# Two-layer transformer tail on one core: where the first layer's weights are loaded, and how many query and key buffers there are

## The chip, the core and the metric

The kernel runs on one core of a Trainium2 chip. The metric is the device time of one launch in microseconds (us), and the median of several runs is quoted. A core has a matrix engine (PE), a vector engine (DVE), a scalar engine (ACT), a general engine (POOL) and a queue engine (SP) which here issues every transfer from HBM. Each engine works through its own instructions in the order in which they are written; engines wait for each other by semaphores. A transfer that SP issues lands some microseconds later and then raises its semaphore, but while SP itself waits for a semaphore, nothing that stands behind that wait is issued.

## What is computed

```python
# q, k, v: 2 batches x 8 heads x 768 positions x 64; n_sink = 4, window = 128
scores = scale * np.matmul(q, k.transpose(0, 1, 3, 2))
keep = (pos[None, :] < n_sink) | ((rel >= 0) & (rel < window))
a = softmax(np.where(keep, scores, -1e9))
x = heads_together(np.matmul(a, v))            # 1536 tokens x 512
x = square(maximum(x @ moe_w_in, 0)) @ moe_w_out        # d_ff 2048
h = x @ moe2_w_in                              # d_ff 1024
out = layernorm(h * softmax(h)) * g_ln @ moe2_w_out
```

Everything is float32. The kernel multiplies the two layers' matrices as two float32r parts, high and low (`_hi`, `_lo`), in three products.

## The kernel before

**Attention.** The 16 heads are worked off as 8 pairs p = 0 to 7. A pair is split in three groups m = 0, 1, 2. On PE, one group of one pair is: transposes of the probabilities (`turn_units`, L1465), the product with the values (`weigh`, L1512, one group behind), and then the scores of the group that lies four groups ahead (`score_group`, L1447). So group 0 of pair p + 2 is scored at the end of pair p, and groups 1 and 2 of pair p + 1 within pair p. DVE masks the scores and takes row maxima (L1001), ACT takes the exponentials (L642), POOL scales the rows (L580), and ACT and DVE each copy half of the transposed probabilities (`copy_turned`, L651 and L1020). A score piece may only be written when DVE has masked the piece two before it.

**Loads in attention.** Queries and keys of a pair (`load_qk`, L435 and L436, 384 and 408 KB) go to one of two buffers, p % 2; values (`load_v`, L441 to L449, ten transfers) to one of two as well. The first layer's weights `w1_in` and `w1_out` (4 MB each) come in eight parts of 512 KB + 512 KB (`load_w1`, L472 and L473); a part waits until the part before it has landed. One part is 2 of the 16 chunks of the inner dimension. SP's order for pair p is: wait until pair p - 1's scores are done, load q and k of pair p + 1, wait until pair p - 2 has been weighed (`pv_done`), load v of pair p, load part p of the weights. Part 1 stands before that loop, part 8 behind it. After attention (`x_ready`) the second layer's output weights follow (`w2_out`, 2 MB, L506), then a ring of `w1_out` chunks for the later token tiles (L514).

**Preparing the first weights.** `w_in_first` splits chunks 0 and 1 of `w1_in`: ACT copies the high parts (L689), DVE subtracts them for the low parts (L1107). It stands at the end of pair 0 on both engines, and ACT waits for part 1 there.

**Layer 1, first token tile.** The PE work for chunk j is `hidden` (L1570, 12 matmuls) and `project` (L1588, 12 matmuls); chunks 0 and 1 of `hidden` are mixed into the last pair. On ACT, `chunk` takes relu and square of the hidden values (L699, L704), copies the high part of `w1_out` chunk j (L706) and of `w1_in` chunk j + 2 (L689); DVE makes the low parts (L1116 to L1121, L1107). Before the first `chunk`, ACT waits for all eight parts of both weights:

```python
act.wait_ge(w1_in_sem, 16 * W1_PARTS)
act.wait_ge(w1_out_sem, 16 * W1_PARTS)
chunk(0, 0, 0, 2)
```

After the first tile the layer goes on with products of sums (L1638), then comes layer 2 (L1612, L1647, L1664).

Of the kernel before, what the change touches and what calls it, by code (L numbers as in the profile page):

```python
# [30 lines left out]
W1_PART = D_FF1 // P // W1_PARTS  # L31
FC1 = D_FF1 // P
# [21 lines left out]
def build(nc, q_t, k_t, v, limits_in_dram, w1_in, w1_out, w2_in, w2_out, g_ln, out):  # L54
# [41 lines left out]
    q_sb = att.take("q_sb", [P, 2, SEQ])  # L96
    k_sb = att.take("k_sb", [P, 2, QB // 2, BAND])
# [207 lines left out]
    qk_in = [sem("qk_in_even"), sem("qk_in_odd")]  # L305
# [121 lines left out]
    with block as block:  # L427

        @block.sync
        def _(sp):  # L430
            sp.dma_start(limits_raw[:, :], limits_in_dram.broadcast_to([P, 4])).then_inc(limits_in, 16)

            def load_qk(p):
                b = p % 2
                sp.dma_start(q_sb[:, b, :], q_t[2 * p:2 * p + 2, :, :].rearrange("a d s -> (a d) s")).then_inc(qk_in[b], 16)  # L435
                sp.dma_start(k_sb[:, b, :, :], k_t[2 * p:2 * p + 2, :, :, :].rearrange("a d g s -> (a d) g s")).then_inc(qk_in[b], 16)  # L436
# [24 lines left out]
            load_qk(1)  # L461
# [13 lines left out]
            def banded_loads():  # L475

                sp.wait_ge(scores_done, NP)
                load_qk(2)
                load_w1(1)
                for p in range(2, PAIRS):  # L480
                    if p < LAST:
                        sp.wait_ge(scores_done, NP * p)
                        load_qk(p + 1)
                    sp.wait_ge(pv_done, 2 * (p - 1))
                    load_v(p)
                    load_w1(p)
                load_w1(W1_PARTS)

            def general_loads():
                load_w1(1)  # L490
                for p in range(2, PAIRS):
                    sp.wait_ge(gen_out, 2 * QB * (p - 1))
                    load_qk(p)
                    load_v(p)
                    load_w1(p)
                load_w1(W1_PARTS)
# [9 lines left out]
            sp.dma_start(w2_out_raw[:, :, :], w2_out).then_inc(w2_out_sem, 16)  # L506

# [127 lines left out]
        def _(act):  # L635
# [22 lines left out]
            def banded_attention():  # L658
                for i in range(QB):
                    exp_block(0, i)  # L660
                for p in range(PAIRS):
                    for m in range(NG):
                        copy_turned(p, m)
                        if p < LAST:
                            exp_block(p + 1, 2 * m)
                        if m == 0 and p > 0:
                            x_high(p - 1, 1)
                        if m == 2:
                            x_high(p, 0)
                        if p < LAST:  # L670
                            exp_block(p + 1, 2 * m + 1)
                    if p == 0:
                        w_in_first(1)
                act.wait_ge(w1_in_sem, 16 * W1_PARTS)
                act.wait_ge(w1_out_sem, 16 * W1_PARTS)
# [3 lines left out]
            def general_attention():  # L679
# [4 lines left out]
                w_in_first(W1_PARTS)  # L684


            def w_in_high(n, j):

                nc.scalar.activation(w1_in_hi[:, n % 2, :, :], w1_in_raw[:, j, :, :] if isinstance(j, int) else w1_in_raw[:, bass.ds(j, 1), :, :].rearrange("p a c f -> p (a c) f"), ACT.Copy).then_inc(w1_in_hi_done, 1)  # L689

            def w_in_first(parts):
                act.wait_ge(w1_in_sem, 16 * parts)
# [3 lines left out]
            def chunk(t, j, u, ahead):  # L696
# [7 lines left out]
                nc.scalar.activation(act_sq[:, u, :], ps[:, H_BANK + u, :], ACT.Square).then_inc(sq_done, 1)  # L704
                src = w1_out_raw[:, j, :] if isinstance(j, int) else w1_out_raw[:, bass.ds(j, 1), :].rearrange("p a f -> p (a f)")
# [11 lines left out]
            with act.Else():  # L717
                general_attention()
                act.wait_ge(x_ready, 1)
                act.wait_ge(w1_out_sem, 16 * W1_PARTS)  # L720
# [234 lines left out]
        def _(dve):  # L955
# [72 lines left out]
            def banded_attention():  # L1028
# [5 lines left out]
                for p in range(PAIRS):  # L1034
# [12 lines left out]
                    if p == 0:  # L1047
# [377 lines left out]
        def _(pe):  # L1425
# [3 lines left out]
            def score_group(p, k):  # L1429

                b = p % 2
                for n in GROUPS[k]:
# [3 lines left out]
                    if n == (1 if p == 0 else 0):  # L1436
                        pe.wait_ge(qk_in[b], 16 * QK_LOADS * (p // 2 + 1))
# [347 lines left out]
```

## Time and profile before

| | us |
|---|---|
| median of 3 runs (478.81 to 480.22) | 479.18 |
| the profiled execution | 483.13 |
| its span, first to last instruction | 481.3 |
| attention, up to the last weigh of pair 7 | about 91 |
| layer 1, first tile of tokens, up to the first sum product | about 91 to 177 |

PE is busy 96% of the span. The views that are read below: the *page* gives busy time, share of the span and instructions of each engine. A *timeline* row gives start and duration in us, engine, line, operation, tiles written and read, and in brackets how long the engine had been idle before and who released it. A row of the *stretches* view gives the stretch, its length, the busy time of PE, PE's weight loads, DVE, ACT and POOL (with instructions in brackets), the clock that was granted to PE (1.00 is 2.4 GHz, 0.50 is 1.2 GHz), the busy share of the DMA engines and GB/s. A row of the *chain* gives start, duration and what the chain went through there; a DMA in it reaches from its issue to its landing. SPq rows are issues of transfers by SP.

### The profile page before, as it was taken

The page shows a single profiled execution, that of the slowest core. Times are in us where ns is not written, and L with a number is a line of the kernel's source. Part 1 is how long each engine was busy: PE and PEld are TensorE (multiplying, and loading weights), DVE is VectorE, ACT ScalarE, POOL GpSimd, SP SyncE. Part 2 cuts the span into 40 slices and gives each one's busy share as a digit, 9 for nine tenths or more (in the row PEclk, how much of TensorE's full clock was granted, in tenths as well). Part 3 has the DMA queues.
Part 4 walks back from the last instruction along what each step waited for, and adds up shares of the span by engine and source line. Part 5 has one row for each costly group of instructions (what it writes and reads, how often), then busy time and mean ns, then how long its engine had stood idle before and what let it go on. Part 6 is the DMA issues. An engine that isn't in the chain of part 4 may idle for free.

```text
span 481.3 us, 8578 instructions
## 1 busy us (share of the span) xinstructions
PE 462.0 (96%) x3250; PEld 377.3 (78%) x3250; DVE 325.5 (68%) x790; ACT 293.2 (61%) x624; POOL 86.4 (18%) x95
## 2 busy tenths in 40 slices
PE   6889888899999999999999999999999999999997
PEld 4668677678888887888888888888888888888875
DVE  6668777344568865776655856997669595958471
ACT  4859887425776554776756677765265556454541
POOL 4625565002433000000000200043203030000000
PEclk9959999989999999999999999999999999999999
DMA  6575986440000200111011033431000101010011
GB/s 210 165 248 160 335 277 190 155 177 0 0 1 0 58 29 23 30 36 45 25 42 44 22 132 114 139 96 48 0 0 1 44 1 44 1 44 23 22 44 44
DMA packets 20218, 36.94 MB, mean 77 GB/s; under 512 B 4944, under 2 KB 9296, under 8 KB 20048
## 3 DMA queue, kind: packets, MB, share of 16 engines
q1 hardware_dynamic: 20176, 36.39, 23.5%
q8 instruction: 25, 0.41, 0.3%
q14 instruction: 17, 0.14, 0.1%
HBM read 33.23 MB, written 3.15 MB: 76 GB/s over the span
## 4 chain that ended last, share of the span: by engine, by line
PE 78%; SPq 8%; DMA 6%; DVE 4%; ACT 1%; issue 1%; ACTq 0%
PE ps L1588 27%; PE ps L1638 15%; PE ps L1664 13%; PE ps L1612 10%; PE ps L1570 8%; DMA k_sb<-in_k_t 3%; DMA w_out_raw<-in_w_out 2%; PE ps L1647 2%; SPq L449 2%; SPq L448 1%; PE ps L1447 1%; DMA w_in_raw<-in_w_in 1%; SPq L441 1%; PE ps L1512 1%; SPq L446 1%
## 5 line engine op out<-in xcount | busy, mean ns | idle before, releaser
L1588 PE MATMUL ps<-act_hi,w_out_hi 128*128 128x512 f32 x192 | 74.7, 389 | 0.0
L1588 PE MATMUL ps<-act_hi,w_out_lo 128*128 128x512 f32 x192 | 74.7, 389 | 0.0
L1588 PE MATMUL ps<-act_lo,w_out_hi 128*128 128x512 f32 x192 | 74.7, 389 | 0.0
L642 ACT ACTIVATE probs<-probs,neg_max 128x208 f32<-128x208 f32 (+2 forms) x96 | 43.2, 454 | 7.7 <-DVE neg_max L1001 7.7
L580 POOL TENSOR_TENSOR probs<-probs,row_inv 128x416 f32<-128x416 f32 (+2 forms) x48 | 40.5, 865 | 36.5 <-DVE row_inv L1014 36.5
L1447 PE MATMUL ps<-k_sb,q_sb 64*64 64x128 f32 (+4 forms) x640 | 33.4, 316 | 10.4 <-DMA k_sb<-in_k_t 5.7
L1588 PEld LDWEIGHTS ps<-act_lo,w_out_hi 128*128 128x128 f32 x192 | 36.0, 188 | 7.5
L1588 PEld LDWEIGHTS ps<-act_hi,w_out_lo 128*128 128x128 f32 x192 | 36.0, 188 | 7.5
L1588 PEld LDWEIGHTS ps<-act_hi,w_out_hi 128*128 128x128 f32 x192 | 36.1, 188 | 7.4
L790 ACT ACTIVATE e_snaps_home<-e_snaps_home 128x512 f32<-128x512 f32 x32 | 20.1, 628 | 35.4 <-DVE e_snaps_home L1232 35.4
L1664 PE MATMUL ps<-w_out_hi,ln_hi 128*128 128x512 f32 x96 | 38.3, 399 | 0.1
L1664 PE MATMUL ps<-w_out_hi,ln_lo_sb 128*128 128x512 f32 x96 | 37.5, 391 | 0.0
L1664 PE MATMUL ps<-w_out_lo,ln_hi 128*128 128x512 f32 x96 | 37.4, 390 | 0.0
L1447 PEld LDWEIGHTS ps<-k_sb,q_sb 64*64 64x64 f32 x640 | 22.6, 154 | 17.4 <-DMA k_sb<-in_k_t 6.8
L1116 DVE CAST act_hi<-act_sq 128x512 fp32r<-128x512 f32 x16 | 6.8, 428 | 32.3 <-ACT act_sq L704 29.1
L895 ACT ACTIVATE expo<-neg_h,ff_negmax 128x1024 f32<-128x1024 f32 x12 | 13.8, 1152 | 24.1 <-DVE ff_negmax L1344 24.0
L1570 PE MATMUL ps<-x_hi,w_in_hi 128*128 128x512 f32 x64 | 26.1, 407 | 2.4 <-DVE w_in_lo L1107 2.4
L1337 DVE CUSTOM_DVE_ANT_0 neg_h<-ps,snaps 128x512 f32<-128x512 f32 x18 | 12.2, 684 | 21.2 <-PE ps L1612 21.2
L608 POOL TENSOR_TENSOR w_out_lo<-w_out_raw,w_out_hi 128x512 fp32r<-128x512 f32 x8 | 17.3, 2160 | 51.5 <-ACT w_out_hi L747 51.5
L699 ACT ACTIVATE ps<-ps 128x512 f32<-128x512 f32 x16 | 9.3, 582 | 27.6 <-PE ps L1570 23.9
L1570 PE MATMUL ps<-x_lo,w_in_hi 128*128 128x512 f32 x64 | 25.4, 397 | 0.0
L1570 PE MATMUL ps<-x_hi,w_in_lo 128*128 128x512 f32 x64 | 25.4, 397 | 0.0
(190 smaller groups left out, 1156.4 us busy)
## 6 DMA issues: line engine op xcount, KB each, us to landing
w_out_ring<-in_w_out SPq DMA_DIRECT2D x32, 256.0 KB, 2.6
w_in_raw<-in_w_in SPq DMA_DIRECT2D x12, 512.0 KB, 3.8
w_out_raw<-in_w_out SPq DMA_DIRECT2D x8, 512.0 KB, 5.7
v_sb<-in_v SPq DMA_DIRECT2D x16, 192.0 KB, 4.1
out<-out_sb SPq DMA_DIRECT2D x12, 256.0 KB, 2.0
k_sb<-in_k_t SPq DMA_DIRECT2D x7, 408.0 KB, 7.1
q_sb<-in_q_t SPq DMA_DIRECT2D x7, 384.0 KB, 5.1
v_mix<-in_v SPq DMA_DIRECT2D x32, 64.0 KB, 2.7
```

The lines of the kernel that those rows point to most:

```text
L580: pool.tensor_tensor(rows, rows, inv, ALU.mult).then_inc(probs_ready, 1)
L608: pool.tensor_tensor(w2_out_lo[:, f, :], w2_out_raw[:, f, :], w2_out_hi[:, f, :], ALU.subtract).then_inc(w2_ready, 1)
L642: last = nc.scalar.activation(probs[:, b, u, cols], probs[:, b, u, cols], ACT.Exp, scale=-1.0, bias=neg_max[:, b, u, i:i + 1], accum_out=r ...
L790: nc.scalar.activation(part, part, ACT.Relu).then_inc(e_relu_done, 1)
L895: nc.scalar.activation(expo[:, u, :], neg_h[:, u, :], ACT.Exp, scale=-1.0, bias=ff_negmax[:, u:u + 1], accum_out=ff_sum[:, u:u + 1]).then_ ...
L1337: dve.tensor_tensor_reduce(out=neg_h[:, u, 512 * f:512 * (f + 1)], in0=first, in1=snaps[:, part, :], scale=-1.0, scalar=-LOWEST, op0=ALU.a ...
L1447: last = mm(ps[HQ * h:HQ * (h + 1), score_bank(g, u), start:start + size], q_sb[rows, b, i * P + HQ * h:i * P + HQ * (h + 1)], keys[:, key ...
L1570: last = mm(ps[:, H_BANK + u, :], w[:, u, c, :], x[:, c, t * TILE1:(t + 1) * TILE1], start=(c == 0 and m == 0), stop=(c == DC - 1 and m == 2))
L1588: last = mm(ps[:, Y_BANK[t] + c, :], w[slot][:, c * P:(c + 1) * P], a[slot], start=(first and m == 0), stop=(final and m == 2), skip_group ...
L1612: last = mm(ps[:, PROD_BANK[n], :], y[:, c, :], w[:, c, :], start=(FRESH[n] and c == 0 and m == 0), stop=(c == 1 and m == 2), skip_group_c ...
L1638: last = mm(ps[:, E_BANK[q % 2][n], :], w[:, c, :], x[:, c, :], start=(FRESH[n] and c == 0 and m == 0), stop=(c == 1 and m == 2), skip_gro ...
L1664: last = mm(ps[:, O_BANK + u, :], a, w[:, f, :], start=(f == 0 and m == 0), stop=(f == FC2 - 1 and m == 2))
```

## The change

Queries and keys get three buffers, p % 3, with a semaphore for each. In SP's loop, the q and k load of pair p + 1 now waits for the scores of pair p - 2 (it was p - 1), and that of pair 2 waits for nothing. The weights of layer 1 no longer come once per pair: part 1 stands behind the values of pair 3, part 2 behind those of pair 5, parts 3 and 4 behind those of pair 7, and parts 5 to 8 behind `w2_out`, after `x_ready`. `w_in_first` moves from the end of pair 0 to the end of pair 5 on ACT and on DVE. The wait of ACT for all eight parts is gone; each copy of a high part waits for the part that it reads.

```diff
+W1_AT = {3: 1, 5: 2}
+W1_EARLY = 4
+QK_BUFFERS = 3
-    q_sb = att.take("q_sb", [P, 2, SEQ])
-    k_sb = att.take("k_sb", [P, 2, QB // 2, BAND])
+    q_sb = att.take("q_sb", [P, QK_BUFFERS, SEQ])
+    k_sb = att.take("k_sb", [P, QK_BUFFERS, QB // 2, BAND])
...
-                sp.wait_ge(scores_done, NP)
-                load_qk(2)
-                load_w1(1)
+                load_qk(2, 2)
                 for p in range(2, PAIRS):
                     if p < LAST:
-                        sp.wait_ge(scores_done, NP * p)
-                        load_qk(p + 1)
+                        sp.wait_ge(scores_done, NP * (p - 1))
+                        load_qk(p + 1, (p + 1) % QK_BUFFERS)
                     sp.wait_ge(pv_done, 2 * (p - 1))
                     load_v(p)
-                    load_w1(p)
-                load_w1(W1_PARTS)
+                    if p in W1_AT:
+                        load_w1(W1_AT[p])
+                for part in range(len(W1_AT) + 1, W1_EARLY + 1):
+                    load_w1(part)
...
             sp.wait_ge(x_ready, 1)
             sp.dma_start(w2_out_raw[:, :, :], w2_out).then_inc(w2_out_sem, 16)
+            for part in range(W1_EARLY + 1, W1_PARTS + 1):
+                load_w1(part)
...
-                    if p == 0:
-                        w_in_first(1)
-                act.wait_ge(w1_in_sem, 16 * W1_PARTS)
-                act.wait_ge(w1_out_sem, 16 * W1_PARTS)
+                    if p == 5:
+                        w_in_first()
                 chunk(0, 0, 0, 2)
...
             def w_in_high(n, j):
+                act.wait_ge(w1_in_sem, 16 * (j // W1_PART + 1))
...
+                act.wait_ge(w1_out_sem, 16 * (j // W1_PART + 1))
                 src = w1_out_raw[:, j, :] if isinstance(j, int) else w1_out_raw[:, bass.ds(j, 1), :].rearrange("p a f -> p (a f)")
                 nc.scalar.activation(w1_out_hi[:, u, :], src, ACT.Copy).then_inc(w1_out_hi_done, 1)
```

In the rows of instructions that follow, the words in brackets are the semaphores that an instruction waits for. First SP's queue behind the values of pair 3, up to those of pair 4; before:

```order
L449 DMA v_mix<-in_v 16x4x64
L472 DMA w_in_raw<-in_w_in 128x1024 [waits w1_out_loaded,w1_in_loaded]
L473 DMA w_out_raw<-in_w_out 128x1024
L435 DMA q_sb<-in_q_t 128x768 [waits scores_done]
L436 DMA k_sb<-in_k_t 128x816
L441 DMA v_sb<-in_v 128x384 [waits pv_done]
```

and now:

```order
L451 DMA v_mix<-in_v 16x4x64
L474 DMA w_in_raw<-in_w_in 128x1024
L475 DMA w_out_raw<-in_w_out 128x1024
L437 DMA q_sb<-in_q_t 128x768 [waits scores_done]
L438 DMA k_sb<-in_k_t 128x816
L443 DMA v_sb<-in_v 128x384 [waits pv_done]
```

Here, as behind the values of pair 5, a part of the weights still stands ahead of q and k (of pair 5, and of pair 7); behind those of pairs 2, 4 and 6 there is none any more, and q and k of pair 2 have none behind them.

Then DVE where the low parts of the first weights are made (`w_in_lo`); before, at the end of pair 0:

```order
L1014 RECIPROCAL row_inv<-row_den 128x2x2 [waits den_done]
L1020 COPY pt_sb<-ps 128x8x64 [waits turned]
L1107 TENSOR_TENSOR w_in_lo<-w_in_raw,w_in_hi 128x512 [waits w1_in_hi_done] x2
L1001 ISA probs,neg_max<-ps,mask_first 128x128 [waits scores_done]
L1001 ISA neg_max 128x1
```

and now, at the end of pair 5:

```order
L1016 RECIPROCAL row_inv<-row_den 128x2x2 [waits den_done]
L1022 COPY pt_sb<-ps 128x8x64 [waits turned]
L1109 TENSOR_TENSOR w_in_lo<-w_in_raw,w_in_hi 128x512 [waits w1_in_hi_done] x2
L1003 ISA probs,neg_max<-ps,mask_first 128x128 [waits scores_done]
L1003 ISA neg_max 128x1
```

In both places the two subtractions stand ahead of the masks of the first score group of the pair after next (2 before, 7 now).

## Rows read from the trace of the kernel before

**Rows 1.** The page: span, and PE's busy time.
```profile
span 481.3 us, 8578 instructions
PE 462.0 (96%) x3250; PEld 377.3 (78%) x3250; DVE 325.5 (68%) x790; ACT 293.2 (61%) x624; POOL 86.4 (18%) x95
```

**Rows 2.** Stretches: an attention pair without waits, one with, and layer 1.
```profile
39.10:47.12 8.02, 8.02 (x192) 6.52 (x189) 6.93 (x36) 7.67 (x30) 5.07 (x6) 1.00 0.46 114
...
65.56:75.30 9.74, 8.09 (x192) 6.52 (x189) 6.92 (x36) 7.78 (x30) 5.06 (x6) 1.00 0.85 284
...
101.00:200.00 99.00, 98.60 (x436) 81.32 (x435) 66.22 (x103) 59.28 (x102) 17.28 (x8) 1.00 0.08 27
```

**Rows 3.** Timeline of PE: the instructions behind its waits, 20 to 97 us.
```profile
22.86 0.88 PE L1447 MATMUL ps<-k_sb,q_sb 64*64 64x128 f32 x16 [1.82 <-DMA k_sb<-in_k_t]
...
28.80 1.61 PE L1447 MATMUL ps<-k_sb,q_sb 64*64 64x128 f32 x24 [2.04 <-DVE neg_max L1001]
...
54.44 0.88 PE L1447 MATMUL ps<-k_sb,q_sb 64*64 64x128 f32 x16 [1.63 <-DMA k_sb<-in_k_t]
...
63.16 0.88 PE L1447 MATMUL ps<-k_sb,q_sb 64*64 64x128 f32 x16 [0.63 <-DMA k_sb<-in_k_t]
...
72.90 0.88 PE L1447 MATMUL ps<-k_sb,q_sb 64*64 64x128 f32 x16 [1.65 <-DMA k_sb<-in_k_t]
...
96.62 0.80 PE L1570 MATMUL ps<-x_hi,w_in_hi 128*128 128x512 f32 x1 [2.40 <-DVE w_in_lo L1107]
```

**Rows 4.** Stretches of half a microsecond in which the granted clock changes.
```profile
24.50:25.00 0.50, 0.50 (x14) 0.50 (x11) 0.00 (x0) 0.00 (x0) 0.00 (x0) 0.57 1.01 344
...
34.50:35.00 0.50, 0.50 (x16) 0.28 (x8) 0.08 (x2) 0.00 (x0) 0.00 (x0) 0.69 0.96 180
...
96.00:96.50 0.50, 0.00 (x0) 0.00 (x0) 0.50 (x2) 0.50 (x2) 0.00 (x0) 0.75 0.00 0
...
99.50:100.00 0.50, 0.50 (x4) 0.40 (x3) 0.00 (x0) 0.00 (x0) 0.00 (x0) 0.83 0.79 328
```

**Rows 5.** Timelines of ACT and DVE: the first weights, end of pair 0.
```profile
25.68 1.15 ACT L689 ACTIVATE w_in_hi<-w_in_raw 128x512 fp32r<-128x512 f32 x2 [2.79 <-DMA w_in_raw<-in_w_in]
...
26.34 1.29 DVE L1107 TENSOR_TENSOR w_in_lo<-w_in_raw,w_in_hi 128x512 fp32r<-128x512 f32 x2 [5.42 <-ACT w_in_hi L689]
```

**Rows 6.** Timeline of SP's issues, and last the chain's row for keys 5.
```profile
18.18 0.35 SPq L435 DMA_DIRECT2D q_sb<-in_q_t  x1
...
39.21 1.16 SPq L441 DMA_DIRECT2D v_sb<-in_v  x2
...
45.77 0.37 SPq L472 DMA_DIRECT2D w_in_raw<-in_w_in  x1
...
47.15 7.25 DMA k_sb<-in_k_t
```

**Rows 7.** Timelines of ACT, DVE and PE around the end of pair 5.
```profile
72.90 0.19 ACT L642 ACTIVATION_READ_ACCUMULATOR probs<-probs,neg_max 128x1 f32 x1
73.85 0.29 DVE L1001 CUSTOM_DVE_ANT_0 probs<-ps,mask_first 128x128 f32<-128x128 f32 x1 [2.72 <-PE ps L1447]
...
75.30 1.30 PE L1447 MATMUL ps<-k_sb,q_sb 64*64 64x208 f32 x32
```

**Rows 8.** Timelines of PE, ACT and DVE: from hidden 0 to the weights of chunk 2.
```profile
89.81 0.40 PE L1570 MATMUL ps<-x_lo,w_in_hi 128*128 128x512 f32 x1
...
92.96 0.58 ACT L699 ACTIVATE ps<-ps 128x512 f32<-128x512 f32 x1 [3.70 <-DMA w_out_raw<-in_w_out]
...
95.88 0.69 DVE L1107 TENSOR_TENSOR w_in_lo<-w_in_raw,w_in_hi 128x512 fp32r<-128x512 f32 x1
```

**Rows 9.** The chain: hidden 2 and hidden 8; then landing of `w2_out` (L506).
```profile
96.62 4.43 PE ps L1570 x12
...
133.69 2.72 PE ps L1570 x12
...
DMA to landing us min/median/max: 8.5/8.5/8.5
```

More of the change, by code:

```diff
@@ L304, in build @@
     qk_first = sem("qk_first_loaded")
-    qk_in = [sem("qk_in_even"), sem("qk_in_odd")]
+    qk_in = [sem(f"qk_in{n}") for n in range(QK_BUFFERS)]
     v_in = [sem("v_in_even"), sem("v_in_odd")]
@@ L431, in _, with load_qk @@
             sp.dma_start(limits_raw[:, :], limits_in_dram.broadcast_to([P, 4])).then_inc(limits_in, 16)
-            def load_qk(p):
-                b = p % 2
+            def load_qk(p, b):
                 sp.dma_start(q_sb[:, b, :], q_t[2 * p:2 * p + 2, :, :].rearrange("a d s -> (a d) s")).then_inc(qk_in[b], 16)
@@ L460, in _ @@
             load_first_qk()
-            load_qk(1)
+            load_qk(1, 1)
             load_v(0)
@@ L492, in general_loads @@
                     sp.wait_ge(gen_out, 2 * QB * (p - 1))
-                    load_qk(p)
+                    load_qk(p, p % 2)
                     load_v(p)
-                    load_w1(p)
-                load_w1(W1_PARTS)
+                    if p <= W1_EARLY:
+                        load_w1(p)
             sp.wait_ge(path_ready, 1)
@@ L683, in general_attention, with w_in_first @@
                                          accum_out=gen_sum[:, :]).then_inc(gen_exp_done, 1)
-                w_in_first(W1_PARTS)
+                w_in_first()
             def w_in_high(n, j):
+                act.wait_ge(w1_in_sem, 16 * (j // W1_PART + 1))
                 nc.scalar.activation(w1_in_hi[:, n % 2, :, :], w1_in_raw[:, j, :, :] if isinstance(j, int) else w1_in_raw[:, bass.ds(j, 1), :, :].rearrange("p a c f -> p (a c) f"), ACT.Copy).then_inc(w1_in_hi_done, 1)
-            def w_in_first(parts):
-                act.wait_ge(w1_in_sem, 16 * parts)
+            def w_in_first():
                 w_in_high(0, 0)
@@ L719, in _ @@
                 act.wait_ge(x_ready, 1)
-                act.wait_ge(w1_out_sem, 16 * W1_PARTS)
                 chunk(0, 0, 0, 2)
@@ L1046, in banded_attention @@
                             x_low(p - 1, 1)
-                    if p == 0:
+                    if p == 5:
                         w_in_first()
@@ L1429, in score_group @@
             def score_group(p, k):
-                b = p % 2
+                b = p % QK_BUFFERS
                 for n in GROUPS[k]:
@@ L1436, in score_group @@
                     if n == (1 if p == 0 else 0):
-                        pe.wait_ge(qk_in[b], 16 * QK_LOADS * (p // 2 + 1))
+                        pe.wait_ge(qk_in[b], 16 * QK_LOADS * (p // QK_BUFFERS + 1))
                     if g >= 2:
```

## The prediction

> **What bounds the kernel now.** I read the page first: PE is busy 462.0 of 481.3 us [rows 1], so at most some 19 us can be won by closing PE's gaps, and everything else must come out of stretches in which PE runs slowly. The stretches show where that is not: from 101 to 200 us PE is busy 98.60 of 99.00 us at full clock [rows 2], and nothing that the change touches makes a PE instruction there shorter. What is left is attention and its seam to layer 1. An attention pair without a wait takes 8.02 us, with PE busy all the time; ACT, with 7.67 us, is close behind [rows 2]. PE's timeline then names six waits [rows 3]: keys arriving late for pairs 2, 5, 6 and 7 (1.82, 1.63, 0.63, 1.65 us), DVE late at 28.80 us (2.04) and DVE late at 96.62 us (2.40). Two of them stand beside a low clock, 1.2 GHz: it falls at about 24.7 us, two microseconds after the wait for keys 2, and rises at about 34.7; it falls again at about 96.25, within the last wait, and rises at about 99.6 [rows 4]. The reader is to see that the prize is about 10 us of waits plus what the two low stretches cost, all of it between 22 and 101 us.
>
> **First part: the weights go out of pair 0.** At the end of pair 0 ACT sits 2.79 us for the first weights, then copies, and DVE, which sat 5.42 us for ACT, makes the low parts until 26.34 + 1.29 = 27.63 us [rows 5]. The masks for pair 2 stand behind that on DVE, and PE's scores behind the masks: the 2.04 us wait [rows 3]. With the step moved to pair 5 nothing is late at this place. Its price: from the first score group of pair 2 (22.86) to the second of pair 3 (39.10) the trace takes 16.24 us. A pair is 8.02, and from a first to a second group it is 75.30 - 72.90 = 2.40 us [rows 3, 7]; so at full clock 10.42 would do. The excess is 5.8 us, 2.04 of it the wait and 3.8 the low clock over 24.7 to 34.7, which is 8 us of work, or 0.47 us lost per microsecond of low clock.
>
> What of this comes back depends on the clock. Keys 2 will be as late as now: their queries are issued at 18.18 us with SP's issues standing back to back ahead of them [rows 6], and the score wait that the change removes there was already met. Behind them, queries and keys 3 take the weights' place on the DMA engines. So the 1.82 us wait stays, and I let the clock fall behind it as now, but rise sooner, since PE then works without a gap; the other low stretch of this trace lasted 3.4 us [rows 4], which at 0.47 costs 1.6. The gain is 5.8 - 1.6 = **4.2 us**. The bounds are 5.8 (no fall) and 2.0 (the wait goes, the clock stays low as long).
>
> A rule stands against this reading. The Trainium skill, "TensorE: Matmul & The Clock Gate", section "HAM oscillation — how this bites in real kernels", warns only of idle gaps that are longer than any of these. By it the gap of 1.82 us would cost nothing at the clock. The trace does not agree: the fall at 24.7 us follows a wait of 1.82, while behind that of 1.65 there is none, with the clock at 1.00 over the whole stretch [rows 2].
>
> **Second part: the third buffer.** One would expect the waits for keys 5, 6 and 7 to go. But in none of them did SP wait for a buffer; it was late because q and k stand in one queue behind values and weights. Take keys 5: SP begins the values of pair 3 at 39.21, when the weighing of pair 1 is done, reaches the weights at 45.77, issues keys 5 at 47.15, and they land 7.25 us later, at 54.40 [rows 6], 15.2 us after 39.21. PE wanted them at 54.44 - 1.63 = 52.81, 13.6 us after. The order rows show exactly this queue behind the values of pair 3 and of pair 5 in the new kernel too: values, one part of the weights, q and k. The new wait lies earlier, but it does not decide. So keys 5 and 7 are late by the same 1.6 us, gain **0** (bounds: 1.6 if fewer transfers in flight let SP's long issues, such as the 1.16 us for two values [rows 6], go through faster; a loss of 0.7 if they land 0.7 later still). Only keys 6 have no weights ahead now; 1 MB less brings them in before they are wanted: **0.6 us** gained [rows 3].
>
> **Third part: the step at the end of pair 5.** ACT is free there at 72.90 + 0.19 = 73.09 us [rows 7]. By rows 5 DVE has both low parts 27.63 - 25.68 = 1.95 us after ACT begins, so at 75.04 instead of being free for the masks of pair 7 at 73.85 [rows 7]. In pair 0 PE's scores went on 28.80 - 27.63 = 1.17 us after the low parts; here that is 76.21. PE would be there at 75.30 plus the first of four equal pieces of its 1.30 us, 75.63 [rows 7]. That is a new wait of 0.6 us, if keys 7 come 1.65 us late as now; without that delay PE would arrive at 73.98 and wait 2.2. So the two belong together: about 2.2 us in all against 1.65 now, a loss of **0.6 us** either way. ACT's 1.15 us lies in its own idle time then; bound for what it could add later in pair 6, where ACT has 0.35 us of slack per pair: 0.8 us.
>
> **Fourth part: the wait before layer 1.** ACT waits 3.70 us for the last part of the weights [rows 8]. The hidden values it needs end at 89.81 + 0.40, about 90.2. With parts 1 and 2 long there, it can begin at 90.2 rather than at 92.96, 2.8 us earlier, and the low part for chunk 2, which ends at 95.88 + 0.69 = 96.57 [rows 8], comes at 93.8. PE is done with hidden 1 at 96.62 - 2.40 = 94.22 [rows 3]. So that wait goes whole, with 0.4 us to spare, and the low clock behind it as well: hidden 2 took 4.43 us where hidden 8 takes 2.72 [rows 9], 1.7 us. Gain 2.4 + 1.7 = **4.1 us** (lower bound 2.4, if the clock falls there anyway).
>
> What takes cover is the loads of parts 5 to 8. They follow `w2_out`, whose 2 MB land in 8.5 us [rows 9]; half as much again makes 12.8 us for part 5, as an estimate from that row. Hidden 8, its first user, starts 37.1 us after hidden 2 [rows 9], 35.4 with hidden 2 at full clock, and ACT and DVE need some 4 us ahead of it. So 18 us are spare; each further part may take 10.9 us (four times 2.72), and even a whole 8.5 stays under that. Cost nothing. The ring loads wait for later chunks, so they lose nothing to the four parts ahead of them; the waits added on ACT are for data long there.
>
> **The sum.** 4.2 + 0.6 - 0.6 + 4.1 = 8.3 us. The profiled execution took 483.13 us, its span 481.3 and 1.83 around it; it would come to about 474.8. The median of 479.18 is 3.95 lower, but the gaps should be the same, so I forecast 479.18 - 8.3 = **470.9 us**.
>
> **The rivals.**
> - *The buffers work after all.* With half the weights gone from attention, SP's long issues shrink and keys 5 land 1.6 us sooner. Against it: the same queue, the same megabyte ahead. 8.3 + 1.6 gives 469.3. Chance 0.2.
> - *The wait for keys 2 leaves the clock alone*, as the waits of 1.63 and 1.65 did, or because q and k 3 hinder keys 2 less than the weights did and the wait is shorter. Against it is the fall at 24.7. 8.3 + 1.6 gives 469.3. Chance 0.13. The rule of the Trainium skill named above ("TensorE: Matmul & The Clock Gate", the section on HAM oscillation) would have it so.
> - *A new low stretch.* The 2.2 us around the end of pair 5 lie in two waits close together, and waits of 1.82 and 2.40 had a fall with them. It costs the 1.6 to 1.7 of such a stretch: 472.5. Chance 0.13.
> - *Slower than before.* `w2_out` and the parts share the DMA engines; were part 5 to land later than 31 us after hidden 2, every microsecond would stop PE. From 41 us on, over three times the estimate of 12.8, the kernel is slower by over 0.3%, above 480.6. Chance 0.03.
> - *It does not do what it says*: the third buffer, alone, brings no load forward, as worked out above; that is in the forecast already. That the other parts fail as well and the time stays within 0.3% has 0.03.
>
> **How the numbers follow.** The forecast has 0.48. All favourable bounds give 5.8 + 1.6 + 0.6 - 0.6 + 4.1 = 11.5 (467.7); 2.0 for the first part with a new low stretch and the low clock kept at the seam gives 2.0 + 0.6 - 0.6 - 1.6 + 2.4 = 2.8 (476.4), which needs three misfortunes at once and is left out in part. Range 467.5 to 474.5. A measurement of this kernel can tell 0.3%, 1.4 us, from no change: faster 0.94, within 0.3% 0.03, slower 0.03.
>
> **What would show it.** In the new profile: no DVE wait of PE near 28 us and a low stretch from about 24.7 of some 3 us; waits for keys of about 1.6 us ahead of the first scores of pairs 5 and 7, none for pair 6; a wait for DVE of about 0.6 in the second score group of pair 7; ACT starting relu right behind hidden 0; hidden 2 in 2.72 us behind hidden 1 without a gap; no wait for weights from chunk 2 on. I am wrong if keys 5 and 7 come in time, if the clock stays low for longer than one short stretch in pair 1, or if ACT waits for parts 3 to 8.

## The result, and the profile after

The changed kernel takes 472.77 us (median of four runs, 471.73 to 474.68) beside 479.21 for the kernel before (478.81 to 480.22): a ratio of 0.9867, interval 0.9831 to 0.9903, which is 6.4 us faster (4.6 to 8.1). On a second chip it was 0.985 (0.9804 to 0.9896). The forecast was 470.9, in a range of 467.5 to 474.5. The two profiled executions took 483.13 and 474.68 us, 8.45 apart; the forecast for the second was 474.8.

The page of the changed kernel, span and busy time, against [rows 1]:

```profile
span 472.9 us, 8577 instructions
...
PE 457.9 (97%) x3250; PEld 375.0 (79%) x3250; DVE 325.7 (69%) x790; ACT 293.3 (62%) x624; POOL 86.4 (18%) x95
```

No instruction was won or lost on PE (3250 in both). The span is 8.4 us shorter, PE's busy time 4.1 us: about half came out of PE's gaps, the rest, taken over all stretches, out of matmuls that no longer run at 1.2 GHz.

To see where, both traces are cut at the same PE instructions: the first scores of pair 2, the second score groups of pairs 3 to 6, the third score group of pair 7, and the first matmul of output chunk 0. The stretches of the changed kernel (columns: from and to, length, busy time of PE, PEld, DVE, ACT and POOL, granted clock, share of the DMA engines, GB/s):

```profile
22.38:32.80 10.42, 10.42 (x245) 8.40 (x245) 8.37 (x44) 8.50 (x33) 5.07 (x6) 1.00 0.46 136
40.82:51.87 11.05, 9.16 (x193) 7.49 (x189) 7.96 (x39) 8.45 (x33) 5.41 (x7) 0.89 0.86 303
51.87:60.31 8.44, 8.44 (x190) 6.79 (x189) 6.28 (x33) 7.11 (x26) 4.71 (x6) 0.95 0.43 108
60.31:73.70 13.39, 11.32 (x249) 8.61 (x245) 10.73 (x51) 11.45 (x42) 6.79 (x8) 1.00 0.67 225
73.70:92.52 18.82, 17.64 (x251) 14.41 (x249) 9.44 (x28) 11.74 (x32) 5.07 (x6) 1.00 0.46 146
```

The same stretches of the kernel before, where they don't stand in [rows 2]:

```profile
22.86:39.10 16.24, 14.20 (x245) 10.72 (x245) 9.69 (x46) 9.44 (x34) 5.06 (x6) 0.68 0.78 255
...
47.12:56.84 9.72, 8.09 (x192) 6.52 (x189) 6.92 (x36) 8.15 (x32) 5.06 (x6) 1.00 0.88 297
56.84:65.56 8.72, 8.09 (x192) 6.52 (x189) 6.92 (x36) 7.78 (x30) 5.06 (x6) 1.00 0.79 268
65.56:77.98 12.42, 10.77 (x248) 8.59 (x245) 9.55 (x49) 10.02 (x38) 6.79 (x8) 1.00 0.87 306
77.98:100.89 22.91, 19.34 (x251) 15.41 (x249) 10.12 (x29) 11.62 (x32) 5.06 (x6) 0.93 0.49 159
```

| stretch | before | after | gained | forecast |
|---|---|---|---|---|
| up to the first scores of pair 2 | 22.86 | 22.38 | 0.48 | with the next |
| pairs 2 and 3 (the weights left pair 0) | 16.24 | 10.42 | 5.82 | 4.2 |
| pair 4 | 8.02 | 8.02 | 0 | 0 |
| pair 5 (keys 5) | 9.72 | 11.05 | -1.33 | 0 |
| pair 6 (keys 6) | 8.72 | 8.44 | 0.28 | 0.6 |
| pair 7 (keys 7, the step) | 12.42 | 13.39 | -0.97 | -0.6 |
| seam to layer 1 | 22.91 | 18.82 | 4.09 | 4.1 |

The sum is 8.37. PE's timeline names the waits that are left; these are the rows of the changed kernel that answer to [rows 3] (start, length, instruction, and in brackets the idle time before it with what ended that):

```profile
22.38 0.88 PE L1449 MATMUL ps<-k_sb,q_sb 64*64 64x128 f32 x16 [1.62 <-DMA k_sb<-in_k_t]
...
48.40 0.88 PE L1449 MATMUL ps<-k_sb,q_sb 64*64 64x128 f32 x16 [1.89 <-DMA k_sb<-in_k_t]
...
65.94 0.88 PE L1449 MATMUL ps<-k_sb,q_sb 64*64 64x128 f32 x16
...
70.87 0.95 PE L1449 MATMUL ps<-k_sb,q_sb 64*64 64x128 f32 x24 [1.51 <-DVE neg_max L1003]
72.25 0.72 PE L1467 MATMUL ps<-identity,probs 64*128 64x64 f32 x16 [0.43 <-issue]
```

Keys 2 and keys 5 are late as before, keys 7 are not (the row at 65.94 has no wait), and the step that makes the first weights ready, now at the end of pair 5, has a new wait of 1.51 us. Gone are the wait for DVE in pair 2 and the one ahead of hidden 2. A gap marked "issue" has no releaser in the trace.

The clock is where the profile and the forecast part. Half-microseconds of the changed kernel, as in [rows 4]:

```profile
49.00:49.50 0.50, 0.50 (x14) 0.29 (x8) 0.15 (x1) 0.00 (x0) 0.00 (x0) 0.86 0.81 291
...
52.50:53.00 0.50, 0.50 (x14) 0.39 (x13) 0.42 (x2) 0.50 (x3) 0.50 (x1) 0.73 0.18 22
```

Behind the 1.62 us wait for keys 2 the clock stays at 1.00 all the way to 32.80, where before it lay at 1.2 GHz for ten microseconds. Instead it falls behind the 1.89 us wait for keys 5 and rises some 3.5 us later. That is two rivals of the prediction in one execution, at different places and with opposite signs: the clock spared behind keys 2, and a new low stretch, though not at the end of pair 5, where the prediction had put it.

How much of the 8.4 us is such a coincidence, the many runs tell. On one chip the kernel before took 480.61 us in the mean of ten runs at a mean clock of 0.991, the changed one 473.32 in six at 0.997: 7.3 us. (An eleventh run of the kernel before, 484.67 us, counts as slow and is left out.) The runs whose granted clock was 1.00 throughout, from all chips, took 477.07, 477.70, 477.88 and 479.12 before and 471.61, 471.73 and 472.40 after, means 477.9 and 471.9: 6.0 us, with 2 us between the runs of one kernel. So about 6 us are there at full clock, and the rest of the 6.4 to 7.3, some 0.4 to 1.3 us, comes from a clock that is low less often.

### The profile page after: what moved, and what is told of

It reads as the page before. It is cut to its first block, busy times and chain, and to the rows that moved or that the text cites. A ratio compares the mean times of both kernels' runs of the same rounds, so it can differ in the third digit from the quotient of the medians.

```text
span 472.9 us, 8577 instructions
## 1 busy us (share of the span) xinstructions
PE 457.9 (97%) x3250; PEld 375.0 (79%) x3250; DVE 325.7 (69%) x790; ACT 293.3 (62%) x624; POOL 86.4 (18%) x95
## 4 chain that ended last, share of the span: by engine, by line
PE 85%; SPq 5%; DVE 3%; ACT 3%; DMA 2%; issue 1%
PE ps L1590 28%; PE ps L1640 16%; PE ps L1666 13%; PE ps L1614 10%; PE ps L1572 9%; PE ps L1514 3%; PE ps L1449 3%; DMA k_sb<-in_k_t 2%; PE ps L1467 2%; PE ps L1649 2%; SPq L451 1%; SPq L448 1%; ACT probs L646 1%; SPq L450 1%; SPq L449 1%
## 5 line engine op out<-in xcount | busy, mean ns | idle before, releaser
L1449 PE MATMUL ps<-k_sb,q_sb 64*64 64x128 f32 (+4 forms) x640 | 31.1, 300 | 7.9 <-DMA k_sb<-in_k_t 4.2
L1449 PEld LDWEIGHTS ps<-k_sb,q_sb 64*64 64x64 f32 x640 | 21.2, 145 | 13.9 <-DMA k_sb<-in_k_t 4.9
```

The lines of the kernel that those rows point to most:

```text
L1449: last = mm(ps[HQ * h:HQ * (h + 1), score_bank(g, u), start:start + size], q_sb[rows, b, i * P + HQ * h:i * P + HQ * (h + 1)], keys[:, key ...
```

## The experiments

### One part alone

**The third buffer alone.** The kernel before, with three buffers for queries and keys and loads one pair earlier, but the weights where they were:

```diff
-    q_sb = att.take("q_sb", [P, 2, SEQ])
+    q_sb = att.take("q_sb", [P, QK_BUFFERS, SEQ])
...
-                sp.wait_ge(scores_done, NP)
-                load_qk(2)
+                load_qk(2, 2)
...
-                        sp.wait_ge(scores_done, NP * p)
-                        load_qk(p + 1)
+                        sp.wait_ge(scores_done, NP * (p - 1))
+                        load_qk(p + 1, (p + 1) % QK_BUFFERS)
```

> The kernel before with three buffers for queries and keys and the earlier score wait, nothing else changed. My theory (the keys are late because they stand in SP's queue behind values and weights, not for want of a buffer): PE still waits about 1.6 us for keys 5 and 7 and 0.6 for keys 6, time within 0.6 us of before. Rival (the buffer was what held the loads up): these waits go, 3.9 us faster.

Measured: 481.44 beside 481.24 us, ratio 0.9991 (0.9956 to 1.0025), with ten runs. PE's timeline of this kernel:

```profile
23.85 0.88 PE L1446 MATMUL ps<-k_sb,q_sb 64*64 64x128 f32 x16 [2.80 <-DMA k_sb<-in_k_t]
...
60.85 0.88 PE L1446 MATMUL ps<-k_sb,q_sb 64*64 64x128 f32 x16 [1.18 <-DMA k_sb<-in_k_t]
...
92.52 0.50 PE L1569 MATMUL ps<-x_hi,w_in_hi 128*128 128x512 f32 x1 [2.33 <-DVE w_in_lo L1106]
```

The third buffer is worth nothing that can be measured; the interval leaves room for some 2 us. The waits were not the expected ones: keys 5 were late by 0.33 us, keys 6 by 1.18 and keys 7 not at all, where 1.6, 0.6 and 1.6 had been expected. That is no mark of the buffer, since keys 7 also came in time in a kernel with two ("the step alone", below). The seam is as it was (2.33 for DVE). The wait for keys 2 is longer here, 2.80 us, yet the stretch behind it keeps its clock (the number after POOL's busy time is 1.00):

```profile
23.85:33.98 10.13, 8.32 (x189) 6.46 (x189) 8.08 (x37) 7.00 (x25) 3.89 (x5) 1.00 0.58 190
```

**The change without the third buffer.** The changed kernel with `QK_BUFFERS = 2` and the waits that two buffers need:

```diff
-QK_BUFFERS = 3
+QK_BUFFERS = 2
...
-                load_qk(2, 2)
+                sp.wait_ge(scores_done, NP)
+                load_qk(2, 0)
...
-                        sp.wait_ge(scores_done, NP * (p - 1))
+                        sp.wait_ge(scores_done, NP * p)
```

> The changed kernel with only two buffers and the old score wait. My theory: the same as the changed kernel within 0.6 us, about 6.4 us faster than before, wait for keys 5 of about 1.9 us, none for keys 6. Rival (the third buffer carries part of the gain): keys 6 and 7 late again, 2 to 4 us slower than the changed kernel.

Measured: 473.05 us, ratio 0.9851 (0.9789 to 0.9913), as fast as the whole change. In its profiled execution keys 5 were late by 0.20 us and keys 7 by 2.18:

```profile
47.05 0.88 PE L1450 MATMUL ps<-k_sb,q_sb 64*64 64x128 f32 x16 [0.20 <-DMA k_sb<-in_k_t]
...
65.85 0.88 PE L1450 MATMUL ps<-k_sb,q_sb 64*64 64x128 f32 x16 [2.18 <-DMA k_sb<-in_k_t]
```

The two runs agree from both sides: no part of the gain shows as the buffers'.

**The seam alone.** The kernel before with all loads where they were, but ACT waits for each part of the weights as it uses it, not for all of them ahead of chunk 0:

```diff
-                act.wait_ge(w1_in_sem, 16 * W1_PARTS)
-                act.wait_ge(w1_out_sem, 16 * W1_PARTS)
                 chunk(0, 0, 0, 2)
...
+                act.wait_ge(w1_in_sem, 16 * (j // W1_PART + 1))
...
+                act.wait_ge(w1_out_sem, 16 * (j // W1_PART + 1))
```

> The kernel before, with the wait of ACT for all eight parts replaced by a wait of each copy for its own part. My theory: the 2.4 us wait of PE ahead of hidden 2 goes, 2.4 us faster in runs without a low clock there and 4.1 us in runs with one. Rival (the last weights are late for the chunks too and the wait only moves): less than 1 us.

Measured: 478.32 us, ratio 0.9939 (0.9913 to 0.9965), 2.9 us. ACT's timeline shows relu right behind hidden 0, released by PE and no longer by a load:

```profile
90.48 0.58 ACT L698 ACTIVATE ps<-ps 128x512 f32<-128x512 f32 x1 [0.99 <-PE ps L1570]
```

PE has no wait ahead of hidden 2. So the wait of 2.4 us is ended by removing ACT's early wait for everything, as worked out; if that wait is in every execution, about 0.5 of the 1.7 us for the clock is there in the median of runs (the interval, 1.7 to 4.2 us, holds both).

**The step alone.** The kernel before with the first weights made ready in pair 5 instead of pair 0, on ACT and on DVE:

```diff
-                    if p == 0:
+                    if p == 5:
                         w_in_first(1)
...
-                    if p == 0:
+                    if p == 5:
                         w_in_first()
```

> The kernel before, with only the step that prepares the first weights moved from the end of pair 0 to the end of pair 5 on ACT and DVE. My theory: the 2.0 us wait near 28 us goes and about 0.6 us come back at the end of pair 5 beside the late keys 7, so 1.4 to 2.0 us faster in runs at full clock and up to 5 us where the low stretch of 10 us goes too. Rival (the wait for keys 2 and a stall at pair 5 of 2.2 us eat it): within 0.6 us of before.

Measured: 477.94 us, ratio 0.9917 (0.9882 to 0.9952), 4.0 us. The price at the end of pair 5 is there, in PE's timeline, but so is a gain that I hadn't given to this part; ACT's and SP's rows show it:

```profile
72.69 0.95 PE L1447 MATMUL ps<-k_sb,q_sb 64*64 64x128 f32 x24 [1.32 <-DVE neg_max L1001]
...
70.88 0.80 SPq L441 DMA_DIRECT2D v_sb<-in_v  x2
...
89.44 0.58 ACT L699 ACTIVATE ps<-ps 128x512 f32<-128x512 f32 x1 [1.07 <-PE ps L1570]
...
82.03 0.43 SPq L473 DMA_DIRECT2D w_out_raw<-in_w_out  x1
```

The last of the weights is issued at 82.03 us, where in the profile before it was 87.21. Keys 2, 5 and 6 were late here too (2.12, 1.58 and 0.87 us), but keys 7 were in time, so pair 5 was weighed sooner and the values of pair 7, which stand ahead of the last weights, began at 70.88; in the kernel before they began later:

```profile
75.41 1.31 SPq L441 DMA_DIRECT2D v_sb<-in_v  x2
```

So the seam's wait went in this execution too, with the all-parts wait still in the code, and here the two parts share it. The medians can't tell whether that is the rule: 2.9 and 4.0 are 6.9 together, no more than the whole change. What the whole change gains beyond the seam alone is 6.4 to 7.2 less 2.9, some 3.5 to 4.3 us. Loading the weights later was never run by itself, so what it brings beside these two parts is not shown.

### What the late keys and the step cost

**The changed kernel again**, on the second chip:

> The changed kernel again, for comparison on one chip with the three others of this job, and for the spread of its clock: about 6.4 us faster than before; runs with a granted clock of 1.00 some 1.5 to 3 us shorter than one with 0.99.

Measured: 473.7 us (471.61 to 474.27), ratio 0.985 (0.9804 to 0.9896). Its profile has the late keys the other way round. PE's timeline:

```profile
65.87 0.88 PE L1449 MATMUL ps<-k_sb,q_sb 64*64 64x128 f32 x16 [2.62 <-DMA k_sb<-in_k_t]
```

Keys 5 come in time, keys 7 are 2.62 us late, and behind that DVE is no longer late: the step's wait hides behind the keys', as the prediction had it ("the two belong together"). The runs at clock 1.00 took 471.61 and 472.40 us, the other four, at 0.993 to 0.996, 473.58 to 474.27: 1.2 to 2.7 us apart, in the main as expected. Which keys are late changes from execution to execution.

**Keys ahead of values and weights.** The weights are put ahead of the wait for the weighing and one pair later, so that they follow the keys:

```diff
-W1_AT = {3: 1, 5: 2}
+W1_AT = {4: 1, 6: 2}
...
-                    sp.wait_ge(pv_done, 2 * (p - 1))
-                    load_v(p)
                     if p in W1_AT:
                         load_w1(W1_AT[p])
+                    sp.wait_ge(pv_done, 2 * (p - 1))
+                    load_v(p)
```

> The changed kernel with parts 1 and 2 of the weights issued right behind queries and keys 5 and 7 instead of right ahead of them. My theory (one queue, the megabyte ahead is what makes keys 5 late): the 1.9 us wait for keys 5 goes, and the low clock behind it; 1.5 to 3 us faster than the changed kernel. Rival (the values ahead in the queue alone make them late): the wait stays above 1 us and the time within 0.6 us of the changed kernel.

Measured: 472.31 us beside 473.7 for the changed kernel on the same chip; ratio to the kernel before 0.9842 (0.9795 to 0.9888). That is 1.4 us less, just under the 1.5 to 3 expected, and the two kernels' intervals overlap, so a gain is not shown. No keys are late from pair 3 on, but DVE is, as in the first profile:

```profile
67.84 0.95 PE L1449 MATMUL ps<-k_sb,q_sb 64*64 64x128 f32 x24 [1.05 <-DVE neg_max L1003]
```

**The low parts later.** DVE's step is moved from the end of pair 5 into pair 6, behind work that PE needs sooner:

```diff
-                    if p == 5:
-                        w_in_first()
+                        if p == 6 and m == 0:
+                            w_in_first()
```

> The changed kernel, with DVE's two subtractions for the first weights moved from the end of pair 5 to behind the masks and copies of the first group of pair 6. My theory (DVE blocks the masks of pair 7 while it waits for ACT): the 1.5 us wait of PE in the second score group of pair 7 and the 1.2 us that follow from it go; 1.5 to 2.7 us faster than the changed kernel. Rival (ACT's extra 1.15 us is what delays): within 0.6 us of the changed kernel.

Measured: 474.27 us, ratio 0.9886 (0.9832 to 0.994): no gain on the 473.7, where I had looked for one. Its PE timeline tells why:

```profile
66.02 0.88 PE L1449 MATMUL ps<-k_sb,q_sb 64*64 64x128 f32 x16 [2.59 <-DMA k_sb<-in_k_t]
```

Keys 7 were 2.59 us late in this execution, and that wait covered the whole of what was moved.

**Both together:**

```diff
-W1_AT = {3: 1, 5: 2}
+W1_AT = {4: 1, 6: 2}
...
-                    if p == 5:
-                        w_in_first()
+                        if p == 6 and m == 0:
+                            w_in_first()
```

> Both moves of the two runs before in one kernel. My theory: they add up, 3.5 to 5.5 us faster than the changed kernel, about 467 to 469 us. Rival: with keys and weights on time, ACT at 7.7 of 8.0 us per pair becomes the bound and most of the second gain is lost; less than 3 us.

Measured: 472.44 us, ratio 0.9836 (0.979 to 0.9882), not the 467 to 469 expected. With the weights ahead, the values come late in this execution:

```profile
69.07 0.87 PE L1514 MATMUL ps<-pt_sb,v_sb 128*64 128x256 f32 x8 [0.92 <-DMA v_mix<-in_v]
```

In the run before, which loads alike, no values were late, so one profile doesn't show that they must be. For the keys the profiles do show it. In all five with a part of the weights ahead of keys 5 and 7 (the changed kernel twice, two buffers, the low parts later, and two parts early, below) one or both of these keys are late, the worse of the two by 1.89 to 2.62 us; in all five with the keys ahead (the two runs here and the first three below) neither is. The gain is small all the same, because the next wait, for DVE or for the values, then comes into sight.

### Better versions

Four more kernels ran on a third chip, where the kernel before took 480.84 us. The changed kernel did not run beside them, so they are set against it by their ratios.

**Keys a whole pair earlier**, which is what three buffers allow: queries and keys are loaded two pairs ahead, in front of the values and weights that delayed them.

```diff
                 load_qk(2, 2)
+                sp.wait_ge(scores_done, NP)
+                load_qk(3, 0)
                 for p in range(2, PAIRS):
-                    if p < LAST:
-                        sp.wait_ge(scores_done, NP * (p - 1))
-                        load_qk(p + 1, (p + 1) % QK_BUFFERS)
+                    if p + 2 < PAIRS:
+                        sp.wait_ge(scores_done, NP * p)
+                        load_qk(p + 2, (p + 2) % QK_BUFFERS)
```

> The changed kernel with queries and keys issued one pair earlier, ahead of the values of the pair two before, which three buffers allow. My theory (position in the queue, not the buffer, makes keys late): the waits for keys 5 and 7 go, and 1.0 to 2.0 us are gained on the changed kernel, with the 1.0 to 1.5 us wait for DVE at pair 7 now always in sight. Rival (the DMA engines themselves are too slow in attention): another load, the values, comes late in place of the keys and the time stays within 0.6 us of the changed kernel.

Measured: 473.51 us, ratio 0.9856 (0.9812 to 0.99), as the changed kernel and not 1 to 2 us better. No keys are late in pairs 5 to 7. PE waits for DVE instead, and behind that the clock is low (0.79 in the stretch from 66 to 74):

```profile
67.96 0.95 PE L1451 MATMUL ps<-k_sb,q_sb 64*64 64x128 f32 x24 [1.96 <-DVE neg_max L1005]
...
66.00:74.00 8.00, 5.61 (x95) 4.18 (x96) 6.55 (x33) 4.89 (x19) 3.34 (x4) 0.79 0.52 136
```

**The same with the low parts later**, the move of DVE's step shown above added:

> The run before and DVE's two subtractions moved behind the first group of pair 6. My theory: with the keys on time the wait for DVE is no longer hidden behind them, so moving it now gains the 1.0 to 2.0 us that it did not gain with the keys late; 2.5 to 4 us faster than the changed kernel. Rival: the wait goes to ACT or the values; less than 1.5 us.

Measured: 472.48 us, ratio 0.9855 (0.98 to 0.991), again without the gain expected. The wait for DVE is not gone, it stands one score group later:

```profile
69.31 1.54 PE L1451 MATMUL ps<-k_sb,q_sb 64*64 64x208 f32 x32 [1.52 <-DVE neg_max L1005]
```

My reading had been that the step stands in the wrong place on DVE and blocks the masks behind it. That falls: DVE's 1.3 us of work inside attention made PE wait in either place, 1.05 to 1.96 us in the first (four profiles with keys 7 in time) and 1.52 in the second.

**One part of the weights in attention**, not two, on top of both:

```diff
-W1_AT = {3: 1, 5: 2}
+W1_AT = {3: 1}
```

> The run before with only part 1 of the weights inside attention, parts 2 to 4 behind the values of pair 7. My theory: one megabyte less among keys and values; no wait for keys or values of pairs 5 to 7, another 0 to 1 us. Rival: part 2 comes late for chunk 2 and ACT waits ahead of layer 1, 1 us or more slower than the run before.

Measured: 471.4 us (470.19 to 471.76), ratio 0.9805 (0.9761 to 0.9848), 9.4 us under the kernel before and the lowest median of all. Its intervals still overlap those of the changed kernel (0.9804 to 0.9896 on the second chip), so that it beats the change is likely and not shown. DVE's step keeps its price here too, again 1.52 us in the second score group.

**Two parts early, six late**, a test of the cover behind `w2_out`: with `W1_EARLY = 2` parts 3 and 4 come behind it too.

```diff
-W1_EARLY = 4
+W1_EARLY = 2
```

> The changed kernel with parts 3 to 8 all behind the second layer's weights, to see how much time lies between the landing of a part and its use. My theory (18 us to spare for part 5, so a part needed 11 us earlier has some 3 to 7 less the two microseconds of its own): part 3 lands some 3 us after ACT wants it, PE waits at most 1 us, time within 1 us of the changed kernel. Rival (late parts stop PE at once): 3 us slower or more.

Measured: 472.77 us, ratio 0.9837 (0.9796 to 0.9879), no slower than the changed kernel. ACT now waits for a late part:

```profile
98.05 0.63 ACT L692 ACTIVATE w_in_hi<-w_in_raw 128x512 fp32r<-128x512 f32 x1 [2.86 <-DMA w_in_raw<-in_w_in]
```

PE waits for no weight between 84 and 200 us all the same. So there is room even for part 3 behind `w2_out`, and the rival in which the late parts make the kernel slower is far off.

## Why the prediction was right, point by point

**The direction and the size.** 8.3 us were worked out against the profiled execution, 8.45 came; 474.8 against 474.68. Against the kernel before in many runs it was 6.4 us, and on the second chip 7.2 (the ratios of 0.9867 and 0.985). The step that failed is the last one of the sum, "the gaps should be the same": the profile of before was an execution with more low clock than most (clock 0.986, 483.13 us, 3.95 over the median). In the forecast waits made 4.4 us and the clock 3.9. At full clock the kernels differ by 6.0, 1.6 more, and the clock brings 0.4 to 1.3 in the mean, 2.6 to 3.5 less. The forecast was 1.9 us below the first median because it took a low stretch of ten microseconds, seen once, to be in every execution. That the profile's sum was met to 0.1 us is luck: the first part came 2.1 us better than forecast, and pairs 5 to 7 together 2.0 us worse.

**The weights out of pair 0** gained 6.3 us in the profile instead of 4.2, with the 0.48 us ahead of pair 2 counted in. The wait for DVE at 28.80 is gone as said, and PE runs from 22.38 to 32.80 without a gap. The term was mis-sized by the clock: no fall followed the wait for keys 2 (1.62 us), which was the second rival. It was no chance of this execution: in all ten profiles of kernels with this part moved, the clock is at 1.00 behind keys 2, with waits of 0.97 to 2.10 us. Of the four profiles with these weights still loaded there, only the third buffer alone has no low stretch in pairs 2 and 3. Over the runs, what remains beside the seam (3.5 to 4.3 us) is near the forecast's 4.2 for this part and 0 for the next two together.

**The third buffer** brings nothing by itself: 0.9991 when added alone, 0.9851 when left out of the change. That step was right, and its reason, the queue, fits the ten profiles above. The chain of waits of the changed kernel has keys 5 landing 7.62 us after their issue, the row that answers to the last of [rows 6]:

```profile
40.74 7.62 DMA k_sb<-in_k_t
```

Before it was 7.25. They were 1.89 us late in the profile instead of 1.63, inside the bounds. Keys 6 were in time, as forecast, and 0.42 us of low clock ate most of it. Keys 7 were forecast late and were not; in other executions it was the reverse (2.62 late with keys 5 in time). The value 1.6 for each is then too definite, and keys 7 in time was one of the prediction's own signs of being wrong. It doesn't speak for the first rival, the buffers working after all: with two buffers keys 7 came in time as well (the step alone), and with three they were 2.62 late.

**The step at the end of pair 5** was forecast at -0.6 and cost 0.97. Keys 7 were in time, and for that the prediction gave 2.2 us of wait against the 1.65 of before; the trace has 1.51 and 0.43 marked "issue", 1.94 together, so the waits alone cost 0.3. ACT's and DVE's timelines show the working:

```profile
67.76 1.15 ACT L692 ACTIVATE w_in_hi<-w_in_raw 128x512 fp32r<-128x512 f32 x2
...
68.41 1.29 DVE L1109 TENSOR_TENSOR w_in_lo<-w_in_raw,w_in_hi 128x512 fp32r<-128x512 f32 x2 [2.53 <-ACT w_in_hi L692]
69.63 0.28 DVE L1003 CUSTOM_DVE_ANT_0 probs<-ps,mask_first 128x128 f32<-128x128 f32 x1
```

From ACT's start to the end of the low parts it is 68.41 + 1.29 - 67.76 = 1.94 us, as taken (1.95). The masks follow at 69.63 and PE's scores at 70.87, 1.2 us behind, as taken (1.17). So the mechanism was right. What the prediction lacked is the 0.43 us. PE's transposes wait in the program for DVE's copy of the group before (`pt_high`), and that copy stands behind the late masks:

```profile
71.62 0.53 DVE L1022 COPY pt_sb<-ps 128x384 f32<-128x384 f32 x1
```

It ends at 72.15, and the transposes begin at 72.25. The same 0.43 us stands behind DVE's wait, with the same 0.10 us from the end of the copy to the transposes, in the third buffer alone (there in pair 2), the step alone, the keys ahead and the keys a pair earlier. Although the trace calls it "issue", it is thus very likely a second wait for DVE, and it is about what the price exceeded the forecast by (0.97 against 0.6).

PE also came late to this score group, by a gap in the weight loads of the weighing ahead of it:

```profile
67.27:68.78 1.51, 1.39 (x33) 1.07 (x29) 0.37 (x1) 1.51 (x6) 0.00 (x0) 1.00 0.09 24
...
67.94 0.19 PEld L1514 LDWEIGHTS ps<-pt_sb,v_sb 128*64 128x64 f32 x4 [0.37 <-issue]
```

That cost nothing here: DVE held PE until 70.87 in any case, and the wait of 1.51 us would have been the longer without it, nearer the 2.2 of the prediction.

**The seam** is the best of the terms, 4.09 against 4.1. ACT's and DVE's rows answer to [rows 8], the chain's to [rows 9]:

```profile
85.98 0.58 ACT L701 ACTIVATE ps<-ps 128x512 f32<-128x512 f32 x1 [0.99 <-PE ps L1572]
...
88.90 0.69 DVE L1109 TENSOR_TENSOR w_in_lo<-w_in_raw,w_in_hi 128x512 fp32r<-128x512 f32 x1
...
87.01 5.67 PE ps L1572 x24
```

Relu starts right behind hidden 0, the low part for chunk 2 is done at 88.90 + 0.69 = 89.59, and PE begins hidden 2 at 89.80: 0.2 us to spare, where 0.4 had been worked out. Hidden 1 and 2 take 5.67 us without a gap, near twice 2.72. But the seam alone brought 2.9 in the median, and the step alone took the seam's wait too: the wait hangs on when the last loads began, against when PE is done with attention.

**The cover for the late parts** holds. SP issues part 6 when part 5 has landed:

```profile
90.92 0.92 SPq L475 DMA_DIRECT2D w_out_raw<-in_w_out  x1
100.97 0.33 SPq L474 DMA_DIRECT2D w_in_raw<-in_w_in  x1
```

That is 11.2 us after hidden 2 began at 89.80, where the estimate was 12.8, and neither ACT nor PE waits for a late part in the changed kernel. The rival on the slower side did not come true in any of these runs, with two parts more in the queue either.

**The rivals on the clock** both came true. The one behind keys 2 (0.13) held in all ten profiles. The new low stretch in attention (0.13) is there in five of the ten, and in the first profile it stood behind keys 5, not at the end of pair 5; the two waits there left the clock at 1.00. In the first profile the two left the sum where it was. That a wait tips the clock can't be read from its length: falls followed waits of 1.82 (before), 1.89 (after), 1.94 (two parts early), 1.96 (keys a pair earlier), 2.12 (the step alone), 2.33 and 2.40 (buffers alone and before, at the seam), 2.59 (low parts later), 2.62 (the changed kernel again; 0.50 from 68 to 71 us) and 3.33 and 3.57 us (the seam alone), and even 1.32 and 0.43 us close together (the step alone, end of pair 5); there was none behind 1.62, 1.65, 1.90 (one part in attention), 2.10 (both together), 2.18 (two buffers) and 2.80 (buffers alone). The Trainium skill, "TensorE: Matmul & The Clock Gate", section "What's actually happening", says that the hardware judges activity in a window that runs freely and doesn't start with the kernel, so that the point of a transition varies from run to run. These runs agree as far as they go: the same kernel had its low stretches in different places, with 477.07 us at clock 1.00 and 483.13 at 0.986. They don't show that this is the cause.

**What stays open.** Which wait tips the clock in a given execution. Why the runs at full clock differ by 6.0 us where the named waits of the two profiles differ by some 4.9 (11.6 us before, 6.6 after, all PE waits of 0.2 us or more from 15 to 101 us); no profile of the kernel before at clock 1.00 was taken. What loading the weights later is worth by itself. And PE's gaps in the weighing, below.

## What to carry to other kernels

Before you give a transfer another buffer, look at what its queue is doing: here SP waited for no buffer ahead of the keys that came late in pairs 5 to 7, and they stood behind a megabyte in the same queue, so that a third buffer alone gave a ratio of 0.9991. And before you take away one wait, look which one stands behind it: with the keys in time, PE waited for DVE instead. Waiting for all parts of a load ahead of the first use costs whatever the last part is late by; wait for each part where it is used, and put those with cover behind the tight stretch. Price a low clock from many runs and not from one profile, and sum a forecast with waits and clock apart: here the kernels differed by 6.0 us at full clock and by 0.4 to 1.3 more through the clock, where one profile had given 3.9 to the clock alone.

## What the hardware showed that was not expected

- **Where the clock falls is not settled by the program alone.** The kernel before spread from 477.07 to 484.17 us over the chips, on granted clocks of 1.00 to 0.981. In the changed kernel's profile, as in those of three later kernels, it was at 1.2 GHz between 8 and 15 us as well, which cost nothing that can be seen, since PE waited 1.62 us for keys 2 behind it. Half-microseconds at its two ends:

```profile
8.00:8.50 0.50, 0.24 (x8) 0.00 (x0) 0.50 (x3) 0.50 (x3) 0.07 (x1) 0.90 1.01 384
...
15.00:15.50 0.50, 0.50 (x12) 0.26 (x10) 0.50 (x3) 0.50 (x2) 0.50 (x1) 0.77 0.04 8
```

- **PE stops at the same instruction of the program, for no reason that the trace names.** In the changed kernel on the second chip it stood 0.74 us in the midst of a weighing, and so it did in the kernel before with the third buffer alone, at another time:

```profile
48.70 0.38 PE L1514 MATMUL ps<-pt_sb,v_sb 128*64 128x128 f32 x4 [0.74 <-issue]
...
52.65 0.38 PE L1511 MATMUL ps<-pt_sb,v_sb 128*64 128x128 f32 x4 [0.36 <-issue]
```

  Eight of the fourteen profiles have this gap, of 0.21 to 0.86 us, and in each 845 matmuls stand ahead of it. The other such gaps in a weighing stand behind 970, 1221 (four profiles, the 0.37 at 67.94 among them) and 1346 matmuls: always a multiple of about 125 matmuls and as many weight loads further on. So the place goes with the position in PE's instructions and not with a load or a time. Contention with transfers doesn't explain the one at 67.94, since the DMA engines were 0.09 busy in its stretch. What PE waits for there no run shows.
- **The lateness of the same keys varies by two microseconds** between executions of kernels that load them alike: 1.89 and 0 for keys 5, 0 and 2.62 for keys 7 in the changed kernel. A wait of that size in one profile is a sample.
